# Eight staging places for expert weights, the fourth tile's rows turned by TensorE, and one table value for flag and next expert

**Profile.** How to read it: one execution, slowest core, us unless ns; L and a number is a source line. 1 busy time by engine, 2 the same in 40 slices (tenths; PEclk the granted TensorE clock), 3 DMA queues, 4 the chain that set the end, 5 groups by cost and what they waited for, 6 DMA issues and landing times.

```text
span 646.0 us, 12429 instructions
## 1 busy us (share of the span) xinstructions
PE 625.1 (97%) x4038; PEld 487.7 (76%) x4039; DVE 459.3 (71%) x713; ACT 391.7 (61%) x501; POOL 59.4 (9%) x89
## 2 busy tenths in 40 slices
PE   8799989999999999999999999989999999999996
PEld 6577767687776776776678888768888888888874
DVE  6999999988888689875778678564832563474382
ACT  2899778797678786787887472443522452263260
POOL 5100000000300001100001122010010010100101
PEclk9999998999999999999999999999999999999999
DMA  9904465100523000525000632581821371155150
GB/s 269 285 3 142 156 166 192 66 1 2 163 102 130 1 2 29 170 88 174 1 1 32 221 116 92 182 288 52 258 85 36 95 247 47 50 179 163 49 163 5
DMA packets 46246, 72.66 MB, mean 112 GB/s; under 512 B 9299, under 2 KB 19027, under 8 KB 46208
## 3 DMA queue, kind: packets, MB, share of 16 engines
q1 hardware_dynamic: 27568, 56.66, 27.3%
q10 hardware_dynamic: 15600, 6.35, 4.8%
q0 software_dynamic: 3040, 9.13, 3.7%
HBM read 60.87 MB, written 12.16 MB: 113 GB/s over the span
## 4 chain that ended last, share of the span: by engine, by line
PE 68%; DVE 15%; ACT 7%; issue 5%; DMA 3%; ACTq 2%; POOL 0%; DVEq 0%; POOLq 0%; SPq 0%
PE PS L686 18%; PE PS L826 15%; PE PS L797 15%; PE PS L631 7%; PE PS L806 2%; PE PS L667 2%; DVE ww L1584 2%; DMA raw<-in_w 2%; PE PS L567 2%; PE PS L707 2%; DVE qq L1579 1%; PE PS L583 1%; DVE qq L1596 1%; DVE gl L1602 1%; ACT ww L1098 1%
## 5 line engine op out<-in xcount | busy, mean ns | idle before, releaser
L686 PE MATMUL PS<-WH,gh 128*128 128x512 f32 x256 | 103.6, 405 | 3.1 <-DVE gl L1602 3.1
L686 PE MATMUL PS<-WH,gl 128*128 128x512 f32 x256 | 100.8, 394 | 0.0
L686 PE MATMUL PS<-WL,gh 128*128 128x512 f32 x256 | 100.4, 392 | 0.0
L686 PEld LDWEIGHTS PS<-WH,gh 128*128 128x128 f32 x256 | 48.5, 189 | 22.9 <-issue 6.8
L1207 ACT ACTIVATE hsb<-PS 128x512 f32<-128x512 f32 x42 | 24.5, 597 | 67.3 <-PE PS L797 51.3
L1678 DVE TENSOR_TENSOR WL<-raw,WH 128x1024 f32 (+1 forms) x48 | 57.1, 1218 | 9.6 <-ACT WH L1189 8.9
L826 PE MATMUL PS<-WH,hh 128*128 (+1 forms) x160 | 62.9, 393 | 0.9 <-DVE hl L1699 0.9
L826 PE MATMUL PS<-WH,hl 128*128 (+1 forms) x160 | 62.4, 390 | 0.0
L826 PE MATMUL PS<-WL,hh 128*128 (+1 forms) x160 | 62.3, 389 | 0.0
L1189 ACT ACTIVATE WH<-raw 128x1024 f32 (+1 forms) x48 | 49.2, 1057 | 21.0 <-DMA raw<-in_w 20.4
L1215 ACT ACTIVATE hh<-PS 128x512 fp32r<-128x512 f32 x40 | 22.0, 596 | 63.4 <-PE PS L806 48.1
(11 more groups left out here) (283 smaller groups left out, 1215.9 us busy)
## 6 DMA issues: line engine op xcount, KB each, us to landing
raw<-in_w SPq DMA_DIRECT2D x48, 512.0 KB, 5.5
raw<-in_w_in SPq DMA_DIRECT2D x36, 512.0 KB, 4.8
zy<-by_expert ACTq DMA_DIRECT2D x76, 64.0 KB, 2.0
raw<-in_w_out SPq DMA_DIRECT2D x8, 512.0 KB, 6.2
by_expert<-junk SPq DMA_DIRECT2D x1, 2080.0 KB, 11.2
wr<-in_w_in SPq DMA_DIRECT2D x4, 512.0 KB, 10.2
x_0a<-in_x SPq DMA_DIRECT2D x8, 128.0 KB, 4.4
x_1a<-in_x SPq DMA_DIRECT2D x8, 128.0 KB, 6.2
```

What stands on the lines that cost most here:

```text
L686: mm = pe.matmul(PS[:, 2 + t, :], a[:, v % 2, e, t * P:t * P + P], w[:, 8 + p, e * 512:e * 512 + 512], start=(p == 0 and e == 0 and i == 0 ...
```

**Starting point.**

- median of 3 runs: 647.73 us (645.77 to 649.16)
- profiled execution, its own time: 647.97 us
- span of the trace: 646.0 us
- PE busy: 625.1 us (97%)
- VectorE (DVE) busy: 459.3 us (71%)
- ScalarE (ACT) busy: 391.7 us (61%)
- 48 expert weight loads, median to landing: 5.5 us
- longest chain, by engine: PE 68%, DVE 15%, ACT 7%, issue 5%, DMA 3%

**Task.**

```python
def _moe2_ref(x, expert_emb, tau, w1, w2):
    ...
    logits = xn @ en.T / tau
    expert_idx = np.argmax(logits, axis=1)
    ...
    for e in range(E):                      # N, D, E, F = 2304, 512, 8, 1024
        mask = expert_idx == e
        if not mask.any():
            continue
        h = np.maximum(x[mask] @ w1[e], 0.0)
        out[mask] = gate_w[mask, None] * (h @ w2[e])
```

**Patch.** Blocks 0 to 3 of an expert go to the four places of `raw`, as before, and blocks 4 to 7 to four new places over buffers of the stage that has ended (`qq`, `ysb`), so a block waits for the same block of the expert before. From the second expert on, blocks 2 and later also wait for the fourth tile's rows. These rows come in one transfer into the space of `zy`, right after the row starts are in the table, which is made earlier; TensorE turns them between the halves of the third tile's PA, and VectorE copies the result to `yt`. The flag now holds the order number of the expert to be converted next, so the two engines load one value fewer. In a flagged tile ScalarE converts blocks 0 and 1 between the two halves of `relu`.

```diff
@@ buffers
+        stage = ([raw[:, b] for b in range(NSTAGE)] + [sb_at(f"stage{b}", [P, 1024], F32, qq_at + b * SLOT)[:] for b in range(2)]
+                 + [sb_at(f"stage{2 + b}", [P, 1024], F32, ysb_at + b * SLOT)[:] for b in range(2)])
+        y3 = zy.rearrange("p t c -> p (t c)")
@@ sync
             def expert(e, first_block):
                 for b in range(BLK):
-                    if isinstance(first_block, int) and b < NSTAGE:
-                        sp.wait_ge(hz_mm, 2 + b // 2 + 1)
-                    else:
-                        sp.wait_ge(w_lo, first_block + (b + 1 - NSTAGE))
...
+                    sp.wait_ge(w_lo, first_block + (b + 1 - BLK))
+                    if b == 2:
+                        sp.wait_ge(in_y3, 16)
+                    block_of(e, b, stage[b], in_raw[b])
...
             sp.wait_ge(in_yg, 48)
+            sp.wait_ge(w_lo, BLK)
@@ tensor
             def TY(t):
-                pe.wait_ge(in_yg, at(t, 16, 16))
+                if fourth(t):
+                    pe.wait_ge(in_y3, 16)
+                else:
+                    pe.wait_ge(in_yg, at(t, 16, 16))
...
+                y = y3 if fourth(t) else yg
...
-            pe.wait_ge(tab_rdy, 3)
+            pe.wait_ge(tab_rdy, 4)
...
-            PA((0, 2))
+            PA((0, 2), (0,))
+            TY((0, 3))
+            PA((0, 2), (1,))
             PB(t1, (6, 7))
@@ scalar
             start = start_of((0, 3))
+            act.dma_start(y3, scratch[bass.ds(start, P), 0:DM]).then_inc(in_y3, 16)
+            load_gate((0, 3), start)
...
-            act.wait_ge(tab_rdy, 3)
-            load_turned((0, 3), start)
+            act.wait_ge(tab_rdy, 4)
...
                 if flag:
-                    o = act.value_load(tab[0:1, bass.ds(at(t, 1, T_ORD), 1)], min_val=0, max_val=E - 1)
-                    base = act.snap((o + 1) * BLK)
+                    base = act.snap(to * BLK)
...
                 relu(t, 0)
+                if flag:
+                    for b in (0, 1):
+                        whi(base, b, slot)
                 relu(t, 1)
                 y_hi(after(t))
                 if flag:
-                    for b in range(KT):
+                    for b in range(2, KT):
                         whi(base, b, slot)
@@ vector
+            v.tensor_copy(tab[:, T_START:T_START + TT], tV[:, 5]).then_inc(tab_rdy, 1)
             h_lo(t1, 1)
...
-            link(v.tensor_copy(tab[:, T_START:T_START + TT], tV[:, 5]))
...
+            link(v.tensor_tensor(tV[:, 7], tV[:, 7], tV[:, 6], ALU.mult))
...
-            y_turn((0, 3))
+            dve.wait_ge(ty_t, 4)
+            v.tensor_copy(yt[:], PS[:, y_bank((0, 3)), :].rearrange("p (k m) -> p k m", k=KT)).then_inc(zy_t, 1)
```

More of the change, by code:

```diff
@@ L311, in build @@
         in_wr = [sem(f"in_wr{j}") for j in range(2)]
-        in_raw = [sem(f"in_raw{j}") for j in range(NSTAGE)]
+        in_raw = [sem(f"in_raw{j}") for j in range(BLK)]
         memsets, consts, zpad_rdy = sem("memsets"), sem("consts"), sem("zpad_rdy")
@@ L342, in build @@
         tb_v, tab_rdy = sem("tb_v"), sem("tab_rdy")
-        in_yg, in_zy, in_gt, zy_t = sem("in_yg"), sem("in_zy"), sem("in_gt"), sem("zy_t")
+        in_yg, in_y3, in_zy, in_gt, zy_t = sem("in_yg"), sem("in_y3"), sem("in_zy"), sem("in_gt"), sem("zy_t")
         ty_t, yh_rdy, yl_rdy, gid_rdy = (sem(n) for n in ("ty_t", "yh_rdy", "yl_rdy", "gid_rdy"))
@@ L410, in _, with first_expert, block_of @@
                 stream(r)
+            def first_expert(e):
+                for b in range(BLK):
+                    if b < NSTAGE:
+                        sp.wait_ge(hz_mm, 2 + b // 2 + 1)
+                    else:
+                        sp.wait_ge(w_lo, b + 1 - NSTAGE)
+                    block_of(e, b, raw[:, b % NSTAGE], in_raw[b % NSTAGE])
             def expert(e, first_block):
                 for b in range(BLK):
-                    if isinstance(first_block, int) and b < NSTAGE:
-                        sp.wait_ge(hz_mm, 2 + b // 2 + 1)
-                    else:
-                        sp.wait_ge(w_lo, first_block + (b + 1 - NSTAGE))
[L418 to L421, removed]
+                    sp.wait_ge(w_lo, first_block + (b + 1 - BLK))
+                    if b == 2:
+                        sp.wait_ge(in_y3, 16)
+                    block_of(e, b, stage[b], in_raw[b])
+            def block_of(e, b, to, landed):
+                if b < KT:
+                    sp.dma_start(to, w1_v[bass.ds(e, 1), :, b].rearrange("o p f -> (o p) f")).then_inc(landed, 16)
+                else:
+                    sp.dma_start(to.rearrange("p (j n) -> p j n", j=2),
+                                 w2_v[bass.ds(e * (BLK - KT) + (b - KT), 1)].rearrange("m p j n -> (m p) j n")).then_inc(landed, 16)
             sp.wait_ge(e0_rdy, 1)
-            expert(sp.value_load(etab[0:1, E_FIRST:E_FIRST + 1], min_val=0, max_val=E - 1), 0)
+            first_expert(sp.value_load(etab[0:1, E_FIRST:E_FIRST + 1], min_val=0, max_val=E - 1))
             sp.wait_ge(tab_rdy, 1)
@@ L776, in TY @@
                     pe.wait_ge(idx_rdy, RU[3] + 1)
+                y = y3 if fourth(t) else yg
                 for k in range(KT):
-                    mm = pe.transpose(PS[:, y_bank(t), k * P:k * P + P], yg[:, k:DM:KT], ident[:])
+                    mm = pe.transpose(PS[:, y_bank(t), k * P:k * P + P], y[:, k:DM:KT], ident[:])
                 mm.then_inc(ty_t, 1)
@@ L1176, in start_of, with load_gate @@
                 return act.value_load(tab[0:1, bass.ds(at(t, 1, T_START), 1)], min_val=0, max_val=E * REG - P)
+            def load_gate(t, start):
+                act.dma_start(gt[:], scratch[bass.ds(start, P), GATE:GATE + 2]).then_inc(in_gt, 16)
             def load_turned(t, start):
-                if not fourth(t):
-                    act.wait_ge(zy_t, at(t, 1, -3))
-                    act.wait_ge(gid_rdy, at(t))
+                act.wait_ge(zy_t, at(t, 1, -3))
+                act.wait_ge(gid_rdy, at(t))
                 for q in range(4):
@@ L1184, in load_turned, with whi_first @@
                                   scratch[bass.ds(start, P), q * P:q * P + P].rearrange("(t i) c -> i t c", i=32)).then_inc(in_zy, 16)
-                act.dma_start(gt[:], scratch[bass.ds(start, P), GATE:GATE + 2]).then_inc(in_gt, 16)
+                load_gate(t, start)
+            def whi_first(b):
+                act.wait_ge(in_raw[b % NSTAGE], (b // NSTAGE + 1) * 16)
+                a.activation(WH[:, b], raw[:, b % NSTAGE], ACT.Copy).then_inc(w_hi, 1)
             def whi(base, b, slot):
-                act.wait_ge(in_raw[b % NSTAGE], base * (16 // NSTAGE) + (b // NSTAGE + 1) * 16)
-                a.activation(WH[:, bass.ds(slot + b, 1), :].rearrange("p o n -> p (o n)"), raw[:, b % NSTAGE], ACT.Copy).then_inc(w_hi, 1)
+                act.wait_ge(in_raw[b], base * (16 // BLK) + (2 * 16 if b < NSTAGE else 0))
+                a.activation(WH[:, bass.ds(slot + b, 1), :].rearrange("p o n -> p (o n)"), stage[b], ACT.Copy).then_inc(w_hi, 1)
             def y_hi(t):
@@ L1346, in _ @@
             load(t0)
-            whi(0, 0, 0)
-            whi(0, 1, 0)
+            whi_first(0)
+            whi_first(1)
             split_gz(2)
-            whi(0, 2, 0)
+            whi_first(2)
             y_hi(t0)
-            whi(0, 3, 0)
+            whi_first(3)
             t1, t2 = (0, 1), (0, 2)
@@ L1361, in _ @@
             load(t1)
-            whi(0, 4, 0)
+            whi_first(4)
             gate_exp(3)
-            whi(0, 5, 0)
+            whi_first(5)
             y_out("z")
             squares("z", (0,))
-            whi(0, 6, 0)
+            whi_first(6)
             relu(t0, 0)
             turned("z", 0)
-            whi(0, 7, 0)
+            whi_first(7)
             relu(t0, 1)
@@ L1383, in _, with body @@
             start = start_of((0, 3))
+            act.dma_start(y3, scratch[bass.ds(start, P), 0:DM]).then_inc(in_y3, 16)
+            load_gate((0, 3), start)
             less4 = act.value_load(etab[0:1, E_LESS4:E_LESS4 + 1], min_val=NT - 4, max_val=WT - 4)
-            act.wait_ge(tab_rdy, 3)
-            load_turned((0, 3), start)
-            def body(t, flag):
+            act.wait_ge(tab_rdy, 4)
+            def body(t, flag, to=0):
                 start = start_of(after(t, 2))
                 if flag:
-                    o = act.value_load(tab[0:1, bass.ds(at(t, 1, T_ORD), 1)], min_val=0, max_val=E - 1)
-                    base = act.snap((o + 1) * BLK)
+                    base = act.snap(to * BLK)
                     slot = act.value_load(tab[0:1, bass.ds(at(t, 1, T_OTHER), 1)], min_val=0, max_val=8)
                 relu(t, 0)
+                if flag:
+                    for b in (0, 1):
+                        whi(base, b, slot)
                 relu(t, 1)
@@ L1407, in flagged @@
             def flagged(t):
-                fl = act.value_load(tab[0:1, bass.ds(at(t, 1, T_FLAG), 1)], min_val=0, max_val=1)
-                with act.If(fl > 0):
```

(52 more changed lines are left out.)

**Estimate beforehand.** The prediction took TensorE to bound the kernel where the change acts, idling only at a few places. Gains of 0.3 + 1.66, about 2 us or 0.3%, gave 645.7 us, expected between 643.4 and 648.6 us.

**Outcome.** The kernel needs nearly the same time, 0.32% more.

The changed kernel took 649.57 us (median of 20 runs, 644.8 to 651.59) against 646.81 us before (20 runs, 645.77 to 649.16): a ratio of 1.0032, 95% interval 1.002 to 1.0044. It is slower by 0.3%, outside the forecast range. A second measurement gave 648.38 us (10 runs, 644.46 to 649.73) against 646.75 us before, with a ratio of 1.0008 (0.9987 to 1.0029), which alone would not set it apart from the kernel before. The changed kernel spreads over 6.8 and 5.3 us in the two measurements, the one before over 3.4 and 4.5 us.

What follows compares the result with a forecast made beforehand.

Steps and rivals of the forecast that it cites:

- The four idle times: TensorE standing still in the stretch of the third to fifth tile: 1.11, 0.89, 0.77 and 0.89 us, 3.66 us together.
- the first two: Idle times of 1.11 and 0.89 us, hanging on the fourth tile's rows and VectorE; 0.3 us of 2.0 us won net.
- the last two: Idle times of 0.77 and 0.89 us, from ScalarE finding blocks 4 to 7 not landed; both go, 1.66 us.
- The way to the other side: One transfer shares DMA engines with weight blocks; TensorE waits inside PA, ScalarE is held up: 3.5 us, 651.2 us; slower 0.06.
- the 0.73 us at the last change of expert: TensorE's wait there: PA still waits for four low parts behind the rows' low part, so the 0.73 us stay.

**Why the prediction was wrong.**

**The cause of the slowdown is that the fifth tile's rows land late among weight blocks.** With eight places per expert, the third expert's blocks 0 to 3 wait only for the low parts of the second expert's blocks 0 to 3, where they waited for those of blocks 4 to 7 before, and the second expert's blocks 2 to 7 all come after the fourth tile's rows. Both crowd around the moment at which the fifth tile's rows are asked for. Those rows took up to 7.4 us and, in a second trace, 8.9 us to land, against at most 3.9 us before. VectorE turns them ahead of four low parts of weights, so it stood still for 2.73 and 4.37 us, and TensorE then stood still for 2.29 and 3.90 us before the fifth tile's PA, where it had stood 0.89 us. TensorE's granted clock then fell to half for 3.41 us. With only the third expert's blocks held until those rows were down the kernel took 643.71 us; with only VectorE's turn moved behind the low parts it took 643.86 us; both against 649.57 and 648.38 us, in two measurements, for the kernel as changed and 646.8 us before. It takes both groups of blocks. With blocks 2 to 7 of the second expert not held for the fourth tile's rows, or with only the eight places undone, four blocks still followed the fifth tile's rows after 1.1 us, but into a nearly empty queue, and the rows landed in at most 4.6 and 4.3 us.

**The four idle times, 3.66 us.** The forecast took 0.3 us net off the first two and all 1.66 us off the last two, 2.0 us in all. Of the first two, the first was wholly gone and the second stayed (0.85 after 0.89 us): from the turning of the third tile's rows to the fourth tile's PB the time fell by 0.7 us, four more transposes included. Of the last two, 0.45 and 0.70 us were left before the fifth tile's PA even in the two kernels without the new wait (turn moved, and third expert's blocks held); from the fourth tile's PB to the fifth tile's PA these won 1.5 and 1.3 us. With the fifth tile's wait taken away, the whole time from the turning of the third tile's rows to the fifth tile's PB fell from 34.29 to 32.35 and 32.12 us, by 1.9 and 2.2 us. So the sum of 2.0 us was sized well, partly by luck, since one half was too small and the other too large, and only for a kernel without the new wait; in the kernel as changed the same time rose to 35.40 and 37.17 us.

**The step that failed** is the sentence that with eight places the late blocks are there and both idle times go, followed by "elsewhere TensorE has no gap and nothing is won". It counted what eight places remove, and not what they put in the queue beside the small transfers. Before, with four places, no block was issued between 405 and 418 us, the DMA share from 412 to 418 us was 0.05, and the rows, asked for from 417.25 us on, had nearly nothing ahead of them. After, the share there is 1.03. The trace of before could have told it: it showed that pause, and that VectorE turns the rows ahead of four low parts that do not need them. The Trainium skill, "DMA: Bandwidth & Descriptors", section "Queues, rings and completion order", has each DMA engine take turns between the queue rows that have work, a packet at a time. The traces agree in kind: rows asked for on ScalarE's queue did land in the middle of SyncE's weight blocks, but in 5.3 to 8.9 us in place of 1.9 to 3.9 us.

**The way to the other side** was named as contention of the fourth tile's transfer with the weight blocks, 651.2 us. The kind was right, the tile wrong: the second expert's blocks 2 to 7 are held until the fourth tile's rows are down, which protects the fourth tile (3.1 us to landing), and moves the crowding to the fifth. With that hold removed the fourth tile's rows did take 8.0 us, TensorE waited 2.75 us for them inside PA, and the kernel took 646.6 us.

**The clock was left out.** In the changed kernel's two traces the fifth tile's PA, from its start to that of PB, took 7.04 and 7.17 us, against 5.57 us before, so the fall cost 1.5 and 1.6 us beside the gap. That makes up the difference between traces: against the kernel with the third expert held, PA's start is later by 431.04 - 429.13 = 1.91 us and the half speed adds 1.47 us, together the 3.38 us by which the last expert's PA is later (621.47 against 618.09 us). The spread goes with the clock: the six executions of the changed kernel, out of 30, whose mean granted clock was 0.998 or more took 644.5 to 646.7 us; the other 24 took 646.98 us or more. No trace is of one of the six, so it is not shown whether their gap before the fifth tile's PA was smaller too.

**The end of the kernel.** The forecast left the 0.73 us at the last change of expert as they were. They fell to 0.31 us, and the rest of the span from the fifth tile's PB on became 0.9 us shorter in every trace with eight places, 0.4 us with four. The wait at the last change of expert fell to 0.32 us with four places too, so these 0.4 us do not come from the eight places; what wins them was not isolated, and the split of `relu` and the shorter table reading both remain candidates. The eight places win most of the other half microsecond, behind that wait: from the last tile's PA to the turning of its hidden rows it took 7.32 us before, 7.31 us with four places and 6.94 us with eight, where ScalarE no longer waits for the last expert's blocks 4 to 7.

**Sum.** Won: 2 us from the turning of the third tile's rows to the fifth tile's PB and 0.9 us behind it, 2.9 us, which is what the kernels with the turn moved or the third expert's blocks held measure (646.8 - 643.8 = 3.0 us). The forecast's 645.7 us stood on 647.73 us, the median of three runs of the kernel before; 20 runs gave 646.81 us. Given back in the kernel as changed: 3.3 us in one trace (35.40 - 32.12) and 5.1 us in the other (37.17 - 32.12), at one tile. That makes 0.4 us and 2.2 us slower for these two executions; the two medians were 2.8 and 1.6 us above those of the kernel before.

**What stays open** is how often each kernel's clock falls at 97 us. It is there in the one trace of before and in one of the two of the changed kernel, behind an idle time of 1.8 us that all traces have, and it blurs single executions by up to 1.7 us (half of 3.41 us).

**What to carry to other kernels.**

When deeper staging lets large transfers start earlier, look for the small ones that will be asked for in the middle of them, and for the engine that waits for the small ones with other work behind: the price can be paid there, as it was here. Either put that wait behind the work that doesn't need it, or hold the large transfers until the small one is down; here each alone turned a loss of 0.3% (in one of two measurements not clear of noise) into a gain of 0.45%. And where a new gap on TensorE appears, look whether the granted clock fell, and count the slower products behind it as well: here they were a third to a half of the bill (1.5 and 1.6 us beside gaps grown by 1.4 and 3.0 us).

**What the runs showed of the hardware.**

- TensorE's granted clock fell to half after gaps of 2.29, 3.90 and 2.75 us, each time for 3.41 us, costing 1.5 to 1.7 us more than the gap. The Trainium skill, "TensorE: Matmul & The Clock Gate", section "HAM oscillation — how this bites in real kernels", tells of waits for DMA of some 3 to 5 us that throttle TensorE, so that the next products start cold. The traces agree in kind, but the falls here came after shorter gaps too, of 2.29 and 2.75 us.
- The same idle time of 1.8 us at 96 us was followed by such a fall in two of the traces (96.8 and 97.1 us) and by none in the other five; the changed kernel's two traces, of one and the same program, differ in it.
- A 256 KB transfer of rows of 2 KB took 3.1 us to land with two weight blocks of 512 KB beside it, and 8.0 us with all eight issued around it.
- Four transfers of 64 KB asked for on ScalarE's queue took at most 3.9 to 4.6 us, in three traces, with nearly nothing ahead of them and four 512 KB blocks issued 1.1 us behind them on SyncE's queue, 4.3 to 5.5 us with the second expert's blocks ahead and none behind, and 5.3 to 8.9 us with both.
